# Expert blocks of a fused attention and mixture kernel: six output accumulators in turn, two banks for the first layers

### What is the reference?

```python
# attention: 2 batches, 8 heads, 768 steps, head size 48
for t in range(S):
    S_re, S_im = (ar * S_re - ai * S_im) + k_t v_t, ar * S_im + ai * S_re
    y[:, :, t] = q_t @ S_re
x = y as (1536, 384)
# dense: w_in (384, 2048), w_out (2048, 384)
h = x @ w_in
x = (maximum(h, 0) + log1p(exp(-abs(h)))) @ w_out
# four experts: w1 (384, 1024), w2 (1024, 384)
p = domain_probs / (domain_probs.sum(-1) + 1e-9)
out = sum over e of p[:, e] * (maximum(x @ w1[e], 0) @ w2[e])
```

### What was edited?

The first layers of the experts' tiles use two banks (`h_bank` 0 and 1) in turn, and wait for the tile two before instead of three. The third bank, `h_bank[2]`, joins the output accumulators, so the 3 banks of a block go round among six, and the wait on `o_read` is moved by one.

```diff
             if g < S_TILES:
                 return h_bank[g // 2 % 2][:, g % 2 * PT:(g % 2 + 1) * PT]
-            return h_bank[g % NH][:]
+            return h_bank[g % 2][:]
...
         def out_bank(n, i):
 
-            b = (n * KC + i) % 5
-            return x_bank[b][:] if b < 3 else o_s[:, (b - 3) * TB:(b - 2) * TB]
+            b = (n * KC + i) % 6
+            return x_bank[b][:] if b < 3 else o_s[:, (b - 3) * TB:(b - 2) * TB] if b < 5 else h_bank[2][:]
...
-                if g - NH >= S_TILES:
-                    pe.wait_ge(ge_lo, g - NH - S_TILES + 1)
+                if g - 2 >= S_TILES:
+                    pe.wait_ge(ge_lo, g - 2 - S_TILES + 1)
...
                     for i in range(KC):
-                        if n * KC + i >= 5:
-                            pe.wait_ge(o_read, n * KC + i - 4)
+                        if n * KC + i >= 6:
+                            pe.wait_ge(o_read, n * KC + i - 5)
```

### What did one profiled run look like?

The page is one execution under the profiler, slowest core; times in us unless marked ns, Lnnn a source line. Parts: engine busy times, 40 slices in busy tenths (PEclk is TensorE's granted clock), DMA queues, the critical chain, the costliest instruction groups (busy, mean ns, idle before and its releaser), DMA issues.

```text
span 763.8 us, 10599 instructions
## 1 busy us (share of the span) xinstructions
PE 723.7 (95%) x4340; PEld 642.8 (84%) x4340; DVE 368.5 (48%) x549; ACT 328.8 (43%) x509; POOL 72.4 (9%) x36
## 2 busy tenths in 40 slices
PE   1389999999999999999999999999999999999995
PEld 0278999999999999999888888888888888888884
DVE  5989778887887953447413122121221212222122
ACT  7797457877787755357232112311113211111110
POOL 0000000000000000000042001430106301011010
PEclk9999999999999999999999999999999999999998
DMA  9920001111120000023060033000230000000111
GB/s 282 282 63 22 21 23 42 42 26 39 43 63 2 1 23 1 1 63 106 1 194 15 0 97 97 0 15 1 82 100 12 14 1 15 0 15 1 55 42 45
DMA packets 41259, 37.12 MB, mean 49 GB/s; under 512 B 2567, under 2 KB 39670, under 8 KB 41206
## 3 DMA queue, kind: packets, MB, share of 16 engines
q1 hardware_dynamic: 41206, 36.39, 15.6%
HBM read 33.98 MB, written 2.38 MB: 48 GB/s over the span
## 4 chain that ended last, share of the span: by engine, by line
PE 91%; ACT 4%; DVE 2%; issue 1%; DMA 1%; SPq 0%; ACTq 0%; DVEq 0%
PE h_bank L1263 12%; PE h_bank L1264 12%; PE h_bank L1265 12%; PE o_s L1314 6%; PE o_s L1323 6%; PE o_s L1317 6%; PE x_bank L1314 4%; PE x_bank L1323 4%; PE x_bank L1317 4%; PE x_bank L1161 3%; PE o_s L1275 3%; PE h_bank L1260 3%; PE x_bank L1155 2%; PE x_bank L1200 2%; PE x_bank L1208 2%; PE x_bank L1225 1%
## 5 line engine op out<-in xcount | busy, mean ns | idle before, releaser
L1094 DVE SCALAR_TENSOR_TENSOR gel<-h_bank,geh 128x512 fp32r<-128x512 f32 x96 | 66.5, 693 | 294.1 <-ACT geh L858 294.1
L858 ACT ACTIVATE geh<-h_bank 128x512 fp32r<-128x512 f32 x96 | 57.5, 599 | 301.6 <-PE x_bank L1323 157.7
L1263 PE MATMUL h_bank<-xh,wl 128*128 128x512 f32 (+1 forms) x528 | 183.6, 348 | 0.0
L1265 PE MATMUL h_bank<-xh,wh 128*128 128x512 f32 (+1 forms) x528 | 179.9, 341 | 0.0
L1264 PE MATMUL h_bank<-xl,wh 128*128 128x512 f32 (+1 forms) x528 | 179.9, 341 | 0.0
L1265 PEld LDWEIGHTS h_bank<-xh,wh 128*128 128x128 f32 x528 | 99.7, 189 | 11.3
L1263 PEld LDWEIGHTS h_bank<-xh,wl 128*128 128x128 f32 x528 | 99.9, 189 | 11.1
L1264 PEld LDWEIGHTS h_bank<-xl,wh 128*128 128x128 f32 x528 | 99.8, 189 | 11.0
L693 POOL TENSOR_TENSOR wl<-w_raw,wh 128x768 fp32r<-128x768 f32 x24 | 44.2, 1842 | 512.0 <-ACT wh L830 512.0
L834 ACT ACTIVATE sp<-sp 128x512 f32<-128x512 f32 x48 | 30.3, 632 | 51.2 <-DVE sp L1030 50.9
L1030 DVE TENSOR_SCALAR sp<-h_bank 128x512 uint32<-128x512 uint32 x48 | 33.0, 688 | 31.3 <-PE h_bank L1265 30.7
(11 more groups left out here) (208 smaller groups left out, 1162.5 us busy)
## 6 DMA issues: line engine op xcount, KB each, us to landing
w_raw<-weights SPq DMA_DIRECT2D x96, 192.0 KB, 3.7
share<-shares SPq DMA_DIRECT2D x12, 256.0 KB, 3.3
b_v<-v_rows SPq DMA_DIRECT2D x5, 384.0 KB, 3.2
b_ai<-im_rows SPq DMA_DIRECT2D x4, 384.0 KB, 3.6
b_ar<-re_rows SPq DMA_DIRECT2D x4, 384.0 KB, 3.3
b_k<-k_rows SPq DMA_DIRECT2D x4, 384.0 KB, 3.2
b_q<-q_rows SPq DMA_DIRECT2D x4, 384.0 KB, 3.9
out_t<-acc SPq DMA_DIRECT2D x8, 192.0 KB, 2.5
```

The lines of the kernel that those rows point to most:

```text
L858: act.activation(geh[:, g % NG, :], tile_bank(g), ACT.Relu).then_inc(ge_hi, 1)
L1094: dve.scalar_tensor_tensor(gel[:, g % NG, :], tile_bank(g), 0.0, geh[:, g % NG, :].bitcast(F32), ALU.max, ALU.subtract).then_inc(ge_lo, 1)
L1263: pe.matmul(dst, w_l[:, k, :], xh[:, k, cols], start=k == 0, stop=False)
L1265: mm = pe.matmul(dst, w_h[:, k, :], xh[:, k, cols], start=False, stop=k == KC - 1)
```

### How long did it take before?

| | |
|---|---|
| median of 3 runs | 765.74 us |
| profiled execution: own time | 765.6 us |
| profiled execution: span | 763.8 us |
| TensorE (PE) busy | 723.7 us, 95% of the span |
| VectorE (DVE) busy | 368.5 us, 48% |
| ScalarE (ACT) busy | 328.8 us, 43% |
| GpSimd (POOL) busy | 72.4 us, 9% |
| PE's share of the chain that ended last | 91% |
| mean granted TensorE clock | 0.997 of full speed |

### Faster or slower?

The edit hardly moved the run time (+0.19%).

The changed kernel takes 766.9 us (median of 20 runs, 765.93 to 770.04) against 765.83 us for the kernel before (20 runs beside them, 764.61 to 768.71). The ratio is 1.0019 with a 95% interval of 1.0011 to 1.0027: slower by about 1.4 us (0.8 to 2.1). The two medians by themselves lie 1.07 us apart, inside that interval.

The account below looks back on a forecast made before the run. TensorE was taken to bound the kernel, multiplying without a gap from about 360 us to 755 us. One stop of about 1.5 us was added: 765.74 + 1.5 = 767.2 us, range 765.5 to 768.6.

Parts of the forecast that it names:

- A sixth accumulator bank gains nothing: Handover of accumulators between blocks: it costs nothing before the change, so a sixth bank there gains nothing.
- The two-bank rule is met with room at every other tile: First-layer tiles in the steady state: VectorE's pass ends 2.5 us before the tile that needs it, tiles 4.08 us apart.
- the exception: Tile 104: VectorE's pass on tile 102, late behind a cast awaiting weights, ends at 389.92, after the 388.49 weight load.
- no second stop: Tile 105: the pass it needs is over by 392.14, before even its old start of 392.79.
- The stop: TensorE before tile 104: waits 1.43 us plus some 0.1 us for the semaphore, about 1.5 us.
- Nothing gives it back: TensorE after the stop: full up to the end, so the 1.5 us stays in the kernel's time.
- The way to not slower: Late weights land 1.5 us earlier in most executions, tile 102's pass is in time, kernel stays 765.7 us (within 0.2%: 0.50).

### Why was the prediction right?

**Main cause.** TensorE, which has work without a gap through all expert tiles, stops once for 1.17 us net, because with two banks the first layer of tile 104 must wait until VectorE has read tile 102, and that tile's ReLU stood on ScalarE behind a cast that waited 6.2 us for weights. The kernel takes 766.9 us, ratio 1.0019 (1.0011 to 1.0027). Tightening only the wait, with all banks as before, costs the same (767.27 us, ratio 1.002, 1.001 to 1.003). Moving that cast behind the ReLU, with all of the change in place, gives it back (765.29 us, ratio 0.9995, 0.9986 to 1.0003).

**A sixth accumulator bank gains nothing: held.** The prediction said that the handover of the accumulators cost nothing before. No wait of TensorE from 360 to 755 us is put down to it before or after, and the kernel with the six banks but without the stop (that cast moved behind the ReLU) is not measurably faster than the kernel before. With five banks the room was small, but there was room: the third bank of a new block was the first bank of the old one, and in the kernel before VectorE's pass that frees it is over at 505.13, 1.00 us before the first weight load for it:

```profile
504.45 0.68 DVE L1066 TENSOR_TENSOR yo<-o_s,share 128x512 f32<-128x512 f32 x1
...
506.13 0.19 PEld L1308 LDWEIGHTS o_s<-geh,wl 128*128 128x128 f32 x1
```

The sixth bank was not tried alone.

**The two-bank rule is met with room at every other tile: held.** The prediction took 2.5 us of room from one tile of the kernel before, from the end of VectorE's pass to the first matmul that would need it. What waits is the weight load, which comes 0.22 us sooner. Counted to that load, the changed kernel's profile has 2.0 us or more at 93 of the 94 tiles that wait, and TensorE has one stop in the whole stretch from 360 to 755 us. The room was less even than the prediction has it: at the tile behind the exception, tile 105, the kernel before would have had 392.57 - 392.14 = 0.43 us. In the changed kernel it has 2.88 us, because the stop moved that tile back and the pass before it came sooner; so no second stop followed, as predicted.

**The stop: held, its size a little over.** The prediction took 1.43 us of lateness from one execution of the kernel before, added 0.1 us for the semaphore as an estimate, and came to 1.5 us and 767.2 us. The stop was 1.25 us in the profile of the changed kernel, and 1.26 us in that of the kernel with the wait alone tightened. The cast started 3.16 us after tile 103's first weight load (386.88 - 383.72) against 3.45 us before (387.86 - 384.41), which is 0.29 us sooner; the semaphore took 0.12 us; 1.43 - 0.29 + 0.12 = 1.26. Behind the stop 0.08 us came back, so 1.17 us net. How late the weights land differs from run to run: over six profiled executions, one of each kernel tried, the first late cast began 3.16 to 3.79 us after tile 103. A sum from one trace carries that error. That 767.2 us came so near to 766.9 us is in part luck of the trace it was read from. The ratio of all runs gives about 1.4 us.

**Nothing gives it back: held, but for the 0.08 us.** From the stop to 755 us TensorE had no other wait, so the last matmul moved with it: 756.17 us against 755.69, which is 0.48 us, or 1.17 less the 0.69 us by which that execution had been ahead.

**The way to not slower, weights that land 1.5 us sooner in most runs: did not occur.** Were it so, the median would have stayed at 765.8 us, and in all six profiled executions the cast began 3.16 us or more after tile 103. Nor does the clock make the whole difference. Among executions with a mean granted clock of 0.996 or more, the kernel before has a median of 765.21 us (23 runs) and the one with the wait alone tightened, run beside it, 766.76 us (8 runs), 1.55 us apart; the changed kernel, run at another time, has 766.65 us (12 runs). Whether so short a stop now and then costs some clock as well stays open: 12 of 32 executions with it had a mean clock below 0.996, and 10 of 53 without it. The one of these 12 that was profiled (its clock 0.993) lost its clock at 30 to 50 us, long before the stop, and had 1.00 around the stop.

**A later ReLU in both kernels, which the prediction did not speak of.** With two more casts ahead of it, the ReLU came 1.5 us later still. So delayed, the kernel before does not move (765.65 us, ratio 0.9998, 0.9989 to 1.0007): its third bank puts the need for that pass one tile, 4.08 us, later. The changed kernel goes to 770.31 us (ratio 1.0054, 1.0041 to 1.0067). In the changed kernel the further delay reached TensorE in full, and in the profiled execution 2.79 us of lost clock came on top. The Trainium skill, "Perfetto Trace Analysis", section "Optimizing Tensor Performance", advises that independent matmul groups rotate through different PSUM banks so that reading one overlaps the next group's matmuls. The traces agree: two banks were enough for that at 93 of 94 tiles, and the third was what hid the exception.

### What carries over to other kernels?

Here the third bank was worth nothing in the steady state, as TensorE was busy throughout. What it costs to give up such a bank is read at the latest reader of the whole stage, not at the mean: find the one pass that is late, and ask which tile needs it under the new rule. Of 94 waits, 93 had 2.0 us or more of room and one held TensorE up for 1.25 us. Before spending a bank on such an outlier, look at the order of the engine that is late: moving the cast that waited for a DMA behind a ReLU that was ready took the loss away, at no cost that the runs could measure.

### What did the runs show of the hardware?

The weight load that waited on VectorE's semaphore was issued 0.12 us after the end of that pass in three kernels (388.93 to 389.05, 390.90 to 391.02, 391.71 to 391.83).

A longer stop cost more than its length, in the one run that was profiled with it. After the stop of 1.25 us the granted clock stayed at 1.00, and matmuls of 512 columns started 0.23 us apart as before. In the run with the two added casts the granted clock fell, near the end of a stop of 3.34 us, to 0.50 (1.2 GHz instead of 2.4) and was back at 1.00 just after 398 us. In between, the matmuls started 0.43 us apart, and the tile took 2.79 us more; the mean granted clock was 0.991 to 0.995 in all six runs of that kernel, against 0.996 or more in 23 of 29 runs of the kernel before. The Trainium skill, "TensorE: Matmul & The Clock Gate", "Part 1: The HAM clock gate (the "warmup" mystery)", says that the throttled rate is the default state and that activity releases it; the rows of this run agree, 0.50 after the stop and 0.99 once the tile had been worked off.
